# Two unread bf16 matmuls in each group of attention: a fused attention and mixture-of-experts kernel on one core

**Profiler page.** The page is one execution under the profiler, slowest core; times in us unless marked ns, Lnnn a source line. Parts: engine busy times, 40 slices in busy tenths (PEclk is TensorE's granted clock), DMA queues, the critical chain, the costliest instruction groups (busy, mean ns, idle before and its releaser), DMA issues.

```text
span 631.3 us, 12001 instructions
## 1 busy us (share of the span) xinstructions
PE 613.5 (97%) x4121; PEld 489.8 (78%) x4122; DVE 282.3 (45%) x691; ACT 226.0 (36%) x701; POOL 126.5 (20%) x173
## 2 busy tenths in 40 slices
PE   7799999999999999999999999999899999999995
PEld 4677777777788878888888888899799834888884
DVE  4544444444765668566556652345620111220200
ACT  4656666565433333344344342221121211121110
POOL 4533333333310001022322220001001111001011
PEclk9855555557999999999999999999899999999999
DMA  9745555451000004300000000000392163001001
GB/s 193 165 119 135 129 123 124 112 126 45 5 17 35 17 17 174 144 17 17 33 17 17 26 25 18 11 20 34 116 400 99 34 210 114 7 17 40 9 15 49
DMA packets 69201, 47.67 MB, mean 76 GB/s; under 512 B 56217, under 2 KB 56217, under 8 KB 69169
## 3 DMA queue, kind: packets, MB, share of 16 engines
q1 hardware_dynamic: 64880, 40.88, 22.5%
q0 software_dynamic: 1920, 5.77, 2.6%
q10 hardware_dynamic: 2368, 0.59, 0.5%
HBM read 37.79 MB, written 9.96 MB: 76 GB/s over the span
## 4 chain that ended last, share of the span: by engine, by line
PE 93%; DMA 3%; DVE 1%; issue 1%; SPq 1%; ACT 0%; POOL 0%; ACTq 0%; POOLq 0%; DVEq 0%
PE pair L646 16%; PE bank L646 16%; PE pair L1061 9%; PE bank L1076 8%; PE bank L1187 7%; PE pair L1175 6%; PE bank L813 6%; PE pair L765 5%; PE bank L793 5%; PE pair L782 4%; DMA arena<-in_k 3%; PE pair L1261 3%; PE pair L1854 2%; PE pair L1832 2%; PE bank L1281 1%; PE pair L778 1%
## 5 line engine op out<-in xcount | busy, mean ns | idle before, releaser
L646 PE MATMUL pair<-w_hi,wide_x 128*128 128x512 f32 x288 | 99.1, 403 | 0.0
L646 PE MATMUL bank<-w_hi,wide_x 128*128 128x512 f32 x288 | 92.0, 390 | 0.0
L646 PEld LDWEIGHTS bank<-w_hi,wide_x 128*128 128x128 f32 x288 | 54.1, 188 | 12.9 <-issue 1.7
L646 PEld LDWEIGHTS pair<-w_hi,wide_x 128*128 128x128 f32 x288 | 54.8, 190 | 11.4 <-issue 0.3
L1061 PE MATMUL pair<-wide_x,lead_hi 128*128 128x256 f32 x320 | 58.2, 284 | 0.0
L646 PE MATMUL pair<-w_lo,wide_x 128*128 128x512 f32 x144 | 56.6, 393 | 0.0
L646 PE MATMUL bank<-w_lo,wide_x 128*128 128x512 f32 x144 | 56.0, 389 | 0.0
L1132 POOL DMA_INDIRECT out<-work,lead_sidx x18 | 18.1, 1004 | 187.2 <-ACT work L1116 75.8
L1731 POOL TENSOR_TENSOR rstd<-ln_small 128x1 f32 (+1 forms) x18 | 16.8, 932 | 174.4 <-DVE ln_small L714 174.4
L1061 PEld LDWEIGHTS pair<-wide_x,lead_hi 128*128 128x128 f32 x320 | 50.1, 192 | 0.3
L1061 PE MATMUL pair<-wide_x,lead_lo 128*128 128x256 f32 x160 | 45.3, 283 | 0.0
(11 more groups left out here) (248 smaller groups left out, 1162.9 us busy)
## 6 DMA issues: line engine op xcount, KB each, us to landing
entry<-in_moe_w SPq DMA_DIRECT2D x12, 1024.0 KB, 9.5
arena<-in_q SPq DMA_DIRECT2D x32, 144.0 KB, 2.9
x_dram<-work SPq DMA_DIRECT2D x18, 256.0 KB, 2.0
arena<-in_moe_w SPq DMA_DIRECT2D x8, 512.0 KB, 7.3
arena<-in_k SPq DMA_DIRECT2D x28, 144.0 KB, 3.4
arena<-in_v SPq DMA_DIRECT2D x16, 144.0 KB, 2.8
arena<-in_moe_w_in SPq DMA_DIRECT2D x8, 256.0 KB, 3.2
arena<-in_moe_w_out SPq DMA_DIRECT2D x8, 256.0 KB, 3.9
```

The costliest lines, as they stand in the source:

```text
L646: ins = pe.matmul(ps[:, cols], a, b, start=first and n == 1, stop=last and n == 3 * len(lhs))
```

**Starting point.**

| | us |
|---|---|
| median of three runs | 631.55 (630.54 to 632.98) |
| the profiled execution | 633.1 |
| its span in the trace | 631.3 |
| mean granted TensorE clock | 0.898 |
| TensorE busy | 613.5 (97%) |
| VectorE, ScalarE, GpSimd busy | 282.3, 226.0, 126.5 |

**Computes.**

```python
scores = scale * np.matmul(q, k.transpose(0, 1, 3, 2))      # q, k, v: 4 x 8 heads x 576 x 64, float32
rel = pos[:, None] - pos[None, :]
mask_local = (rel >= 0) & (rel < 32)                        # heads 0 to 3
mask_strided = (rel >= 0) & (pos[None, :] % 32 == pos[:, None] % 32)   # heads 4 to 7
scores = np.where(masks, scores, -1000000000.0)
attn = softmax(scores)
attn_out = np.matmul(attn, v)                               # becomes x, 2304 tokens x 512
...
x = _moe_ref(x, w_in, w_out, g_ln)                          # x @ w_in, SoLU, layer norm, @ w_out
return _moe2_ref(x, ...)                                    # top-1 routing over 8 experts
```

**Patch.**

`stir` is moved up and gets a number of strips of 128 columns (four by default, so 512 columns). Each call of `scores` now runs one `stir` of 512 columns in its score bank, behind the wait and ahead of the mask; each call of `values` runs one of 256 columns in the output bank, behind its waits and ahead of the products. That is in every one of the 48 groups. The real matmuls that follow start their banks anew, so nothing of it is read. The tile `warm` moves from `x_hi`, which the next stage writes while attention still runs, to the unused tile `slot_rest`. The bare semaphore increment (`pause`) ahead of the strided groups' values is dropped. The 14 matmuls ahead of step 0 and the 8 within it stay.

```diff
-        sb("slot_rest", BATCH * 3 * SLOT_COLS - UK - SR // 2)
+        slot_rest = sb("slot_rest", BATCH * 3 * SLOT_COLS - UK - SR // 2)
...
-        warm = x_hi[:, 0:P // 2].bitcast(BF16)
+        warm = slot_rest[:, 0:P // 2].bitcast(BF16)
...
+            def stir(ps, n, strips=HALF // P):
+
+                for _ in range(n):
+                    pe.matmul(ps[:, 0:strips * P], warm, warm.unsqueeze(1).to_broadcast([P, strips, P]), start=True, stop=True)
+
             def scores(i, g):
...
                 wait(pe, exped, NG * i + g - 1)
+                stir(score_ps[g % 2], 1)
                 for hh in range(1 if packed(g) else 2):
                     pe.matmul(score_cols(g, hh, 0, len(blocks)), ident_bf[:, :], mask_of(g), start=True, stop=True)
...
                 wait(pe, o_out, c)
-                if not local and not static(i):
-                    pause(pe)
+                stir(o_ps, 1, 2)
                 for n, hh, t, half in members(g):
...
-            def stir(ps, n):
-
-                for _ in range(n):
-                    pe.matmul(ps, warm, warm.unsqueeze(1).to_broadcast([P, HALF // P, P]), start=True, stop=True)
```

**Predicted.** TensorE was taken as the bound, running at half clock through attention. Terms of -32.3, -1.4, +1.5 and +1.4 us gave -30.8 us from the profiled 633.1 us: 602.3 us, or 601 us for the median, range 592 to 640 us.

**Effect.** Faster: a run takes 4.3% less time than it did.

The changed kernel takes 605.05 us (median of four runs, 604.05 to 605.47) where the kernel before takes 631.98 us (median of four, 630.54 to 632.98): a ratio of 0.957, with an interval of 0.955 to 0.960. The profiled execution took 605.35 us, its span 603.6 us. The prediction was 601 us, in a range of 592 to 640.

What follows compares the result with a forecast made beforehand.

Steps and rivals of the forecast that it cites:

- The filler puts whole-array matmuls into each group, and the clock holds: Attention: 768 filler columns a group keep TensorE's clock high; with TensorE or the issue queue as bound, chance 0.52.
- the rest of the change is worth little: Attention: moving `warm` costs nothing; the 18 dropped semaphore increments gain an estimated 0.8 us in all.
- rival (b): Attention: the clock alternates, waits for loads lowering it and filler lifting it; 628 us, chance 0.14.
- The price: Each group's filler: 0.215 us for 512 columns, 0.107 us for 256, at high clock; 0.63 us together at low clock.
- A step of 14.4 us: Attention from 28.55 to 148.21 us: 6.07 steps at 14.4 us instead of 19.72 us, -32.3 us.
- The reason for 14.4 us: Attention steps: TensorE needs 13.6 us with filler, the SP queue's issuing 13.9 us, so little below 13.9 us is possible.
- Ahead of 28.55 us, +1.5 us: Start of attention: nine score and four value fillers cost 2.4 us, part falling into load stalls, so +1.5 us.
- Behind 148.21 us, -1.4 and +1.4 us: Next stage's first matmuls at full instead of half clock, -1.4 us; three score and seven value fillers there, +1.4 us.
- the first term: Attention from 28.55 to 148.21 us: 119.66 us become 87.4 us, -32.3 us.
- Rival (a): Attention: the clock still falls at 28.2 us and stays low, filler adding +25.8 us; 657 us, chance 0.19.
- Rival (c): Attention: the clock is high but loads bound the step at 16 to 17 us; 611 to 617 us, chance 0.15.

Runs made afterwards that it cites:

- e5: Changed kernel with no filler in steps 0 to 3 and filler from step 4 on: 618.42 us, ratio 0.983 to the kernel before.
- e10: As e8, but ScalarE instead of the SP queue issues each step's two loads of weights: 601.24 us, beside 598.66 us for the repeat of e8.
- e6: Changed kernel with filler in steps 0 to 2 only, none in steps 3 to 8: 620.23 us, ratio 0.980 to the kernel before.
- the repeat: The changed kernel, unaltered, measured once more in a later batch: 606.32 us (604.08 to 618.63, five runs); the profiled run took 618.63 us.
- e3: Changed kernel without either filler, increment ahead of the strided values back, only the move of `warm` left: 631.34 us, ratio 1.000 to the kernel before.
- e7: Changed kernel with each group's filler reading 64 of the 128 partitions: 606.99 us (606.52 to 608.06).
- e2: Changed kernel with only the 256-column filler ahead of the values left: five runs from 614.19 to 641.4 us.
- e1: Changed kernel with only the 512-column filler ahead of the mask left, increment ahead of strided values back: 607.14 us (605.43 to 613.28).
- e8: Changed kernel with step 6's four loads of constants moved behind its strided V: 599.11 us, ratio 0.950 to the kernel before; once more, 598.66 us.
- e4: Changed kernel with twice the filler in each group (2 x 512 and 2 x 256 columns): 609.68 us (608.25 to 610.83).
- e11: As e10, with only the 512-column filler ahead of the mask left: 611.99 us (606.39 to 623.25).

**Why the prediction was right, and where it was off.**

The forecast of a high clock with the loads as the next limit came true; the time is 4 us above the point.

- **The filler puts whole-array matmuls into each group, and the clock holds.** Right in the profiled run: 1.00 from the start to 113 us. That the filler can raise a fallen clock is shown (e5, e10). Whether it also carries a high one over a wait, or only takes up time in which TensorE would have waited, isn't: without filler the clock fell behind waits of 0.41 and 0.75 us (e6), with it behind 1.04 and 0.16 us (the repeat). That the rest of the change is worth little was right too (e3). In part this was luck: in the repeat the same kernel lost the clock for 31 us at waits that it had got through before, and in that run rival (b) holds. The reading behind it, that the slow stretch had only work on parts of the array, was wrong: the earlier trace rows show masks on the whole array in it (`128*128 128x192 bf16`). What in the filler's work makes the difference no run separates; half of its rows served where no stall came (e7).
- **The price, 0.215 us for 512 columns at the high clock, and half of 0.42 us for 256 at the low one.** Right (0.22 us in the timeline; 0.21 us in e2).
- **A step of 14.4 us.** Measured 14.24 us. The stretch from the end of the stall at the start to the first matmul of the next stage takes 118.14 - 27.82 = 90.3 us, not 119.66: -29.3 us where the sum has -32.3. The six steps gave what they should; the missing 3 us lie behind them, in step 7, with its wait of 3.10 us and 4.6 us of attention at half clock after it.
- **The reason for 14.4 us** was half right. The SP queue has nearly no waits left between 50 and 115 us (0.3 us, and the 3.3 us of the V load, which the view of its waits counts as one). TensorE's own 13.6 us bound two of the six steps (13.54 and 13.61 us); the other four have waits for loads, and less filler didn't shorten the steps (e1). But taking 1.1 us a step off the queue didn't shorten the step (e10), so its issue time is not the bound by itself.
- **Ahead of 28.55 us, +1.5 us.** Mis-sized: 27.82 - 28.55 = -0.7 us. The stalls of 1.60 and 1.64 us became none and 0.97 us; the filler ran in their time.
- **Behind 148.21 us, -1.4 and +1.4 us.** Measured +2.4 us: 485.5 us are left where 483.1 were. The -1.4 failed, since the clock was low again when the next stage began, this time because of the stall in step 7.

Together -0.7 - 29.3 + 2.4 = -27.6 us, against 633.1 - 605.35 = 27.75 us measured. Of the 3.2 us by which the sum was off, 3.0 stand in the first term and 2.4 in the two behind 148.21 us, less 2.2 in the one ahead of 28.55 us. What I missed for both is the stall of step 7: I took the queue's time as an average over three steps, and step 6, the only one with four more loads, was one of the three. e8 puts a price on it, 6 us, more than the 4 us between the forecast and the median.

Rival (a), the clock stays low, is refuted. Rival (b), it alternates, is what e10 and e1 show once or twice a run; the changed kernel shows it in step 7, and in its repeat for parts of two steps as well. Rival (c), steps over 16 us at the high clock, is refuted.

**What to carry to other kernels.**

A busy share of 97% says nothing of the clock: read the row PEclk first, and if TensorE is busy at 0.50 with many small matmuls, a few wide unread ones in each group can pay for themselves. Here they cost 0.32 us a group, and a group still takes 14.24 / 6 = 2.4 us in place of 3.3. When a bound goes, look at the queues behind it in every step of the loop and in those that are written out, above all at the one that issues something more, since its slack was made of the time that you take away. And price filler by what is beside it: where the loads are the bound, taking a third of it away gained nothing and made the clock less certain (e1), while doubling it cost 4.6 us and removed nearly every wait, with the clock at 0.996 or more in all four runs (e4). And run such a kernel more than once: a clock that holds in one run can fall in the next.

**What the runs showed that was not expected.**

- 119 us of gapless small matmuls, float32 products and transposes with bf16 masks among them, ran at 0.50. Two fillers a group raised the clock within 7 us in one run (e5, from 78.44 us) and needed 31 us in another (the changed kernel's repeat).
- Filler on 64 rows makes it 0.68 us in place of 0.49 us from the transposes to the next mask, since the next weights don't load under it (e7).
- The filler doesn't make the clock safe, and the length of a wait doesn't say what happens. With both fillers it fell behind waits of 3.10 us and, in the repeat, 1.04 us (the changed kernel) and 1.63 us (e10), and held through 0.97 us (the changed kernel), 1.22 us (e8) and 1.74 us (e10). With the one ahead of the mask alone it fell behind 0.66 us (e1) and held through 1.50 us (e11).
- One DMA of V took 3.30 us to issue behind four loads of constants, the first of 512 KB, where it takes 0.7 us elsewhere.
